# q and k of the later head pairs loaded as 32 by 32 blocks and turned by VectorE

**Profiler page.** The page is one execution under the profiler, slowest core; times in us unless marked ns, Lnnn a source line. Parts: engine busy times, 40 slices in busy tenths (PEclk is TensorE's granted clock), DMA queues, the critical chain, the costliest instruction groups (busy, mean ns, idle before and its releaser), DMA issues.

```text
span 554.9 us, 11675 instructions
## 1 busy us (share of the span) xinstructions
PE 516.1 (93%) x4770; PEld 387.5 (70%) x4770; DVE 224.7 (40%) x484; ACT 190.6 (34%) x498; POOL 101.8 (18%) x163
## 2 busy tenths in 40 slices
PE   5787788999999999999999999999999999999982
PEld 4565576887787787777777877778777788854432
DVE  3667465652546354434252617442223110140113
ACT  4655462433333333424151424323122212221012
POOL 6736204222142031212121212100000000000000
PEclk9889699999999999999999999999999999999997
DMA  9979941321123031111110210106006177599949
GB/s 187 245 164 194 297 124 40 79 52 38 47 48 84 1 89 47 43 47 43 47 44 19 71 46 1 27 1 227 1 0 238 67 271 278 216 395 397 400 168 340
DMA packets 86708, 71.07 MB, mean 128 GB/s; under 512 B 61312, under 2 KB 65920, under 8 KB 86656
## 3 DMA queue, kind: packets, MB, share of 16 engines
q1 hardware_dynamic: 86656, 70.33, 41.9%
HBM read 65.60 MB, written 4.72 MB: 127 GB/s over the span
## 4 chain that ended last, share of the span: by engine, by line
PE 84%; DVE 4%; ACT 4%; DMA 3%; issue 2%; SPq 1%; ACTq 0%; DVEq 0%
PE gateb L1022 27%; PE valb L1022 26%; PE unitb L1032 4%; DMA ktok<-in_k_dram 3%; PE unitb L1122 3%; PE gateb L1141 3%; PE unitb L1046 2%; PE unitb L1071 2%; PE unitb L919 2%; PE unitb L973 2%; PE unitb L954 2%; PE unitb L928 1%; PE unitb L938 1%; DVE w_hl L821 1%; PE unitb L960 1%
## 5 line engine op out<-in xcount | busy, mean ns | idle before, releaser
L1022 PE MATMUL gateb<-w_hl,xhl 128*128 128x512 f32 x648 | 164.2, 403 | 1.4 <-ACT xhl L641 1.4
L1022 PE MATMUL valb<-w_hl,xhl 128*128 128x512 f32 x648 | 162.5, 400 | 0.0
L1022 PEld LDWEIGHTS gateb<-w_hl,xhl 128*128 128x128 f32 x648 | 119.9, 190 | 31.1 <-issue 5.8
L1022 PEld LDWEIGHTS valb<-w_hl,xhl 128*128 128x128 f32 x648 | 118.5, 188 | 25.3 <-issue 1.4
L833 DVE SCALAR_TENSOR_TENSOR hid<-hid,valb 128x512 f32<-128x512 f32 x54 | 37.1, 686 | 119.5 <-PE valb L1022 119.5
L712 ACT ACTIVATE hid<-gateb 128x512 f32<-128x512 f32 x54 | 32.3, 597 | 152.4 <-PE gateb L1022 152.4
L1032 PE MATMUL unitb<-ident,hid 128*128 128x128 f32 x216 | 32.1, 272 | 2.6 <-DVE hid L833 2.6
L630 POOL TENSOR_TENSOR vd<-v 72x256 f32<-72x256 f32 x16 | 12.6, 790 | 116.0 <-PE unitb L954 99.0
L1032 PEld LDWEIGHTS unitb<-ident,hid 128*128 128x128 f32 x216 | 26.4, 140 | 10.1 <-issue 3.8
L641 ACT ACTIVATE hT<-unitb 128x512 f32<-128x512 f32 x54 | 31.8, 594 | 2.1 <-PE unitb L1032 2.1
L622 POOL TENSOR_TENSOR qd<-qT 128x144 f32<-128x144 f32 x16 | 8.4, 526 | 111.6 <-ACT qT L641 111.6
(11 more groups left out here) (171 smaller groups left out, 624.0 us busy)
## 6 DMA issues: line engine op xcount, KB each, us to landing
ew_low<-in_moe_w_dram SPq DMA_DIRECT2D x19, 1024.0 KB, 11.5
ew_high<-in_moe_w_dram SPq DMA_DIRECT2D x13, 1024.0 KB, 7.2
vloc<-in_v_dram SPq DMA_DIRECT2D x64, 80.0 KB, 2.5
qtok<-in_q_dram SPq DMA_DIRECT2D x32, 144.0 KB, 2.8
ktok<-in_k_dram SPq DMA_DIRECT2D x32, 144.0 KB, 2.8
v<-in_v_dram SPq DMA_DIRECT2D x16, 288.0 KB
out_dram<-outs SPq DMA_DIRECT2D x18, 256.0 KB, 3.0
xraw<-in_moe_w_out_dram SPq DMA_DIRECT2D x12, 256.0 KB, 4.4
```

The costliest lines, as they stand in the source:

```text
L1022: last = mm(bank[:, :], xhl[:, i % NX, x, kk, :], w_hl[:, c, m, w, kk, :], start=j == 0, stop=j == len(order) - 1)
```

**Starting point.**

| | before |
|---|---|
| time, median of 3 runs | 555.28 us |
| the profiled execution: its own time, its span | 556.82 us, 554.9 us |
| TensorE busy (weight loads) | 516.1 us, 93% (387.5 us, 70%) |
| VectorE, ScalarE, GpSimd busy | 224.7, 190.6, 101.8 us |
| DMA traffic | 86,708 packets, 71.07 MB, 61,312 of them under 512 B |
| chain that ended last, by engine | TensorE 84%, VectorE 4%, ScalarE 4%, DMA 3% |

**Computes.**

```python
q_d = q.reshape(B, H, Sd, 4, D).mean(axis=3)      # k_d, v_d alike; Sd = 144
out_up = np.repeat(sm_attn(q_d, k_d, v_d), 4, axis=2)
mask = np.abs(pos[:, None] - pos[None, :]) < 4
scores = scale * np.matmul(q, k.transpose(0, 1, 3, 2))
scores = np.where(mask, scores, -1e9)
out_local = softmax(scores) @ v
x = (out_up + out_local)           # -> tokens x 512
x = (sigmoid(x @ w_gate) * (x @ w_val)) @ w_out   # 2304 x 512, d_ff 1536
# then phi logits, softmax over tokens and slots, 8 experts (512 -> 1024 -> 512), combine
```

**Modification.** From pair 5 on, q and k are loaded by eight transfers for each pair instead of four. Each takes 32 features of one head for all 576 tokens and puts them on 32 partitions as 18 blocks, block j holding tokens 32j to 32j+31 on the partitions and 32 features (128 contiguous bytes) along. One VectorE transpose of 128 by 576 then transposes every 32 by 32 block where it stands in the grid, and writes `qT` or `kT`. The units Q0, Q1, K0 and K1 of these pairs are gone from TensorE and ScalarE. The scale of the pooled scores, which ScalarE's copy of q applied, moves into the two exponentials, the mask, and one more small VectorE operation on the row maxima (all pairs).

```diff
+IN_BLOCKS = 5
...
-                out += [(n, own) for n in PARTS.get(name, (name,))]
+                out += [(n, own) for n in (BLOCK_PARTS if own >= IN_BLOCKS else PARTS).get(name, PARTS.get(name, (name,)))]
...
+        q_raw = sb("q_raw", [P, NT * 2 * D], where=tokens)
+        k_raw = sb("k_raw", [P, NT * 2 * D], where=tokens)
+        qtok, ktok = [x[0:TT, :].rearrange("p (t h d) -> p t h d", t=NT, h=2) for x in (q_raw, k_raw)]
+        qblk, kblk = [x[:, 0:S] for x in (q_raw, k_raw)]
...
         def load_pair_qk(sp, g, which):
+            if g >= IN_BLOCKS:
+                for h in range(2):
+                    for e in range(D // TB):
+                        sp.dma_start(blk[h * D + e * TB:h * D + (e + 1) * TB, :].rearrange("r (j n) -> r j n", n=TB),
+                                     src[b][2 * p + h].rearrange("(j r) d -> r j d", r=TB)[:, :, e * TB:(e + 1) * TB]).then_inc(s, 16)
+                return
...
+            elif name == "Qt" and arg + 1 < PAIRS:
+                sp.wait_ge(q_turned, arg - IN_BLOCKS + 1)
+                load_pair_qk(sp, arg + 1, "q")
...
-                copy(qT[:, t0 * TT:t1 * TT], ub[:, 0:(t1 - t0) * TT], SCALE_D).then_inc(free, 1)
+                copy(qT[:, t0 * TT:t1 * TT], ub[:, 0:(t1 - t0) * TT]).then_inc(free, 1)
...
+            elif name in ("Qt", "Kt"):
...
+                dve.wait_ge(arrived, 32 * IN_BLOCKS + 64 * (arg - IN_BLOCKS + 1))
+                wait(dve, pooled, arg)
+                if arg > 0:
+                    wait_unit(dve, ("S1", arg - 1))
+                nc.vector.transpose(dst[:, :], blk).then_inc(turned, 1)
             elif name == "mxd":
...
-                                     negate=True).then_inc(maxd_done, 1)
+                                     negate=True).then_inc(maxd_step, 1)
+                dve.wait_ge(maxd_step, arg + 1)
+                nc.vector.tensor_scalar(negd[:, :], negd[:, :], SCALE_D, None, ALU.mult).then_inc(maxd_done, 1)
...
             elif name in ("S0", "S1"):
+                if arg >= IN_BLOCKS:
+                    pe.wait_ge(q_turned, arg - IN_BLOCKS + 1)
+                    pe.wait_ge(k_turned, arg - IN_BLOCKS + 1)
```

More of the change, by code:

```diff
@@ L38 @@
 PARTS = {"Q": ("Q0", "Q1", "pool_Q"), "K": ("K0", "K1", "pool_K"), "PT": ("PT0", "PT1"), "PdT": ("PdT0", "PdT1")}
+BLOCK_PARTS = {"Q": ("Qt", "pool_Q"), "K": ("Kt", "pool_K")}
 SECOND = {"S0": "S1", "PT0": "PT1", "PdT0": "PdT1", "PV0": "PV1"}
 EXTRA = ("w_hi", "w_lo", "WT", "GP", "GS")
+IN_BLOCKS = 5
 def attention_steps(turns, first, pairs):
@@ L221, in build @@
     HALF = S // 2
+    TB = P // 4
     TT = 96
@@ L317, in build @@
         tokens = ExitStack()
-        qtok = sb("qtok", [TT, NT, 2, D], where=tokens)
-        ktok = sb("ktok", [TT, NT, 2, D], where=tokens)
+        q_raw = sb("q_raw", [P, NT * 2 * D], where=tokens)
+        k_raw = sb("k_raw", [P, NT * 2 * D], where=tokens)
+        qtok, ktok = [x[0:TT, :].rearrange("p (t h d) -> p t h d", t=NT, h=2) for x in (q_raw, k_raw)]
+        qblk, kblk = [x[:, 0:S] for x in (q_raw, k_raw)]
         qT = sb("qT", [P, S], where=tokens)
@@ L434, in build @@
         norm_done = sem("norm_done")
+        maxd_step = sem("maxd_step")
         maxd_done = sem("maxd_done")
+        q_turned, k_turned = sem("q_turned"), sem("k_turned")
         sumd_step = sem("sumd_step")
@@ L512, in load_pair_qk @@
         def load_pair_qk(sp, g, which):
-            src, dst, s = {"q": (q, qtok, q_in), "k": (k, ktok, k_in)}[which]
+            src, dst, blk, s = {"q": (q, qtok, qblk, q_in), "k": (k, ktok, kblk, k_in)}[which]
             b, p = divmod(g, HP)
+            if g >= IN_BLOCKS:
[4 more added lines that the diff above has]
+                return
             for h in range(2):
@@ L602, in sync_step @@
                 load_pair_qk(sp, arg + 1, "k")
+            elif name == "Qt" and arg + 1 < PAIRS:
+                sp.wait_ge(q_turned, arg - IN_BLOCKS + 1)
+                load_pair_qk(sp, arg + 1, "q")
+            elif name == "Kt" and arg + 1 < PAIRS:
+                sp.wait_ge(k_turned, arg - IN_BLOCKS + 1)
+                load_pair_qk(sp, arg + 1, "k")
             elif name == "PV1" and arg + 1 < PAIRS:
@@ L615, in pool_step @@
                 x = name[5]
-                wait_free(gp, (x + "0", arg), (x + "1", arg))
+                if arg >= IN_BLOCKS:
+                    gp.wait_ge(q_turned if x == "Q" else k_turned, arg - IN_BLOCKS + 1)
+                else:
+                    wait_free(gp, (x + "0", arg), (x + "1", arg))
                 if x == "Q":
@@ L658, in act_step @@
                 act.wait_ge(sub_done, arg + 1)
-                nc.scalar.activation(prob[:, arg % 2, :, :], prob[:, arg % 2, :, :], ACT.Exp, scale=SCALE / SCALE_D)\
+                nc.scalar.activation(prob[:, arg % 2, :, :], prob[:, arg % 2, :, :], ACT.Exp, scale=SCALE)\
                     .then_inc(exp_done, 1)
@@ L664, in act_step @@
                 for t in range(ND):
-                    last = nc.scalar.activation(probd[:, t, :], ub[:, t * SD:(t + 1) * SD], ACT.Exp,
+                    last = nc.scalar.activation(probd[:, t, :], ub[:, t * SD:(t + 1) * SD], ACT.Exp, scale=SCALE_D,
                                                 bias=negd[:, t:t + 1], accum_out=smd[:, t:t + 1])
@@ L773, in dve_step @@
                                             ALU.subtract).then_inc(sub_done, 1)
+            elif name in ("Qt", "Kt"):
+                dst, blk, arrived, pooled, turned = {"Qt": (qT, qblk, q_in, q_pooled, q_turned),
+                                                     "Kt": (kT, kblk, k_in, k_pooled, k_turned)}[name]
+                dve.wait_ge(arrived, 32 * IN_BLOCKS + 64 * (arg - IN_BLOCKS + 1))
[3 more added lines that the diff above has]
+                nc.vector.transpose(dst[:, :], blk).then_inc(turned, 1)
             elif name == "mxd":
@@ L888, in needs @@
         def needs(name, arg):
+            if name == "S0" and arg >= IN_BLOCKS:
+                return []
             return [(x, arg) for x in {
@@ L1287, in _ @@
                     nc.gpsimd.affine_select(out=mask[rows, :], in_=mask[rows, :], compare_op=ALU.is_ge,
-                                            fill=MASKED / SCALE * SCALE_D, base=REACH, pattern=[[sign, KW]],
+                                            fill=MASKED / SCALE, base=REACH, pattern=[[sign, KW]],
                                             channel_multiplier=-sign).then_inc(mask_step, 1)
```

**Effect.** The kernel now needs 1.2% less time.

The changed kernel takes 548.17 us, the median of four runs (546.02 to 548.62); the kernel before, timed beside it, 554.71 us (552.81 to 556.22, four runs). The ratio is 0.9876, with a 95% interval of 0.9835 to 0.9917: faster by 4.6 to 9.2 us, where 12.9 us was forecast. The time lies 5.8 us above the forecast point and 0.2 us past the top of the range.

A forecast was written before the change was run, and what follows sets the result against it. The prediction took TensorE alone to bound the steady stretch: 555.3 - 13.9 (132 transposes removed) + 1 (two small head terms) = 542.4 us, within 538.5 to 548.

The forecast's parts named there:

- The direction and the mechanism: Between 150 and 250 us TensorE alone sets the time; taking transposes off it shortens the run; faster by over 0.5% 0.88.
- the saving of 13.9 us: TensorE, all 11 pairs: 132 transposes removed at 0.105 us each, 13.9 us should go.
- VectorE turn: Added VectorE transpose of 576 columns, two per pair: about 0.8 us each, perhaps twice that, beside 12 us of work.
- even a doubling: Loads of q and k: even if the DMA share of 0.21 doubled, a load issued one turn ahead lands in time.
- the feared wait for slow small packets (574 us): S0 in 11 pairs: 128-byte packets make loads exceed 25 us, 3 us wait each, giving 574 us; slower 0.07.
- The head's term: Head: pair 5's block load delaying feed-forward weights, plus one more VectorE step for pooled scores; 1 us for both.
- The first block load: Head, pair 5: stands in the queue before the feed-forward weights and may delay them by some microseconds.
- The other part of the term: Head: pooled scores of its pairs get one more dependent VectorE step; within the 1 us allowed for both.

**Why the prediction was right in direction and too large.**

The direction and the mechanism held. TensorE set the time, being busy for all of the steady stretch; taking transposes from it shortened the run, and nothing that was added made it wait there. What made the kernel faster is the ten later pairs: the stretch with their transposes, from the third block of the feed-forward layer's product on, took 262.9 us in place of 273.1, 10.2 us less, and all that follows took 188.7 us in both kernels. The term that failed was the saving of 13.9 us, 132 transposes at 0.105 us each. It was mis-sized in two ways: the first of the 11 pairs, pair 5, cost 1.9 us where 1.3 us was to be gained, and the ten others gave 10.2 us in place of 12.6.

**The first loss: pair 5's transposes stood in a wait.** The forecast counted all 11 pairs as if TensorE were busy around each. Pair 5 is the first, at 80 us, where TensorE waits for VectorE to finish the second block of the feed-forward layer's product; VectorE's list holds it until 88 us in either kernel. Without the 12 transposes the wait grew from 2.2 to 4.5 us. Behind it the granted clock was near half (0.55 over 88 to 95 us, mostly the 1.2 GHz level; 1.00 before), and the same work up to the next attention step took 7.1 us in place of 4.7. From the first to the third block of the product the pair cost 1.9 us (20.32 against 18.40), where 1.3 us was to be gained. That figure is from one execution of each kernel and is not sharp: the kernel with the later pairs' transposes doubled runs the same program up to there as the kernel before, and in its execution the clock fell too, behind a wait of 2.14 us, and the same two blocks took 1.1 us longer (19.50 us). Against that execution pair 5 cost 0.8 us.

With pair 5 left on TensorE and only the ten later pairs changed, the kernel took 544.7 us, 11.1 us less than the kernel before on the same chip, and the time from the second to the third block was as before the change (5.64 against 5.63 us). With filler matmuls put into the wait and nothing else touched, the clock stayed up, the next 12 matmuls took 3.0 us in place of 4.75, and the kernel took 545.9 us. Over four executions of each, the granted clock of the span was 0.961 to 0.973 in the two kernels with the long wait (the changed one, and one with large packets and small VectorE turns), and 0.971 to 0.975 in the two with pair 5 left or the wait filled. The Trainium skill says in "TensorE: Matmul & The Clock Gate", Part 1, that TensorE's slow clock is the default and that activity releases it. The trace agrees: the fall came with an idle time of 4.5 us, and work put into that time prevented it. How long the idle time must be stays open, as the same 2.1 to 2.2 us brought a fall in one execution and none in another.

**The price of a transpose.** The forecast divided the busy time of 24 transposes, 2.53 us, by 24. On TensorE's timeline of the kernel before, six in a row are busy for 0.66 us, but the next group starts 0.44 to 0.50 us after the first of them:

```profile
152.05 0.66 PE L919 MATMUL unitb<-ident,qtok 96*128 96x96 f32 x6
152.55 0.66 PE L919 MATMUL unitb<-ident,ktok 96*128 96x96 f32 x6
152.99 3.00 PE L1022 MATMUL gateb<-w_hl,xhl 128*128 128x512 f32 x12
```

From 152.05 to 152.99 us twelve transposes hold TensorE for 0.94 us, 0.078 each; the rest of their busy time lies under the matmuls on either side. Doing 120 transposes twice cost 9.3 us by the trace, 0.078 each. The ten later pairs gave 10.2 us, 1.02 a pair or 0.085 for each transpose, where 12.6 us was forecast. The difference between 0.078 and 0.085 fits the change-over to other matmuls: in the kernel before, 12 `gate` matmuls took 2.86 us up to the next start behind a group of transposes (102.64 to 105.50 us) and 2.72 us behind `val` matmuls (360.10 to 362.82 us). The Trainium skill warns in "Perfetto Trace Analysis", Identifying the Most-Contended Engine, that matmul busy time is no good measure of how near TensorE is to its peak, since its instructions are pipelined. In this case it misled about the price of a few instructions too: 0.105 us each by busy time, 0.078 us by their starts.

**What was added cost what was forecast, or less.** A VectorE turn took 0.75 to 0.77 us (forecast 0.8, perhaps twice that). The DMA share rose from 0.21 to 0.25, where even a doubling was allowed for. With 256-byte packets and turns of 32 columns in their place, the time behind the third block of the product was the same within 0.2 us. So the feared wait for slow small packets (574 us) did not come: no wait on q or k stands in the steady stretch.

**The head's term was smaller than 1 us, as far as it shows.** The first block load did put off the issue of the next weights, from 58.35 to 60.74 us. From the issue of pair 5's first load to the first block of the product, the two kernels with that block load took 22.00 and 22.33 us (the changed one, and the one with the filler), the four without it 21.75 to 21.89 us: 0.1 to 0.6 us for the load, by one execution of each. The other part of the term, one more VectorE step for the pooled scores of the head's pairs, can't be seen: ahead of that issue the executions differ by up to 5.4 us, and two with the same program by 1.8 us.

**The sum.** In the two profiled executions: +0.2 us up to 75 us, +1.9 us from 75 to 95 us, -10.2 us behind it, together -8.1 us (554.9 to 546.8 us). The medians differ by 6.5 us; the interval of the ratio, 4.6 to 9.2 us, holds both.

**What to carry to other kernels.**

Price the work taken from a pipelined engine by the distance from its first start to the next group's start, not by its busy time over its count. Ask of each piece whether the engine waits just behind it: what fills a wait gives nothing back when it goes, and if the longer wait lets TensorE's clock fall, the work behind it pays. So leave such a piece where it is, and change the others; here the change from the second pair on took 544.7 us, where the full one took 548.2 us beside a kernel before that was 1.1 us faster.

**What the runs showed of the hardware.**

- A float32 transpose of 96 by 96 holds TensorE for only 0.078 us in a row at the upper clock, while 24 plain float32 matmuls of 128 columns left 48 matmul records and 5.52 us, 0.23 us for each call.
- Half the clock is not always a loss: 12 matmuls ahead of a wait took 4.59 us in place of 3.0, the wait shrank from 2.2 to 0.6 us, and the time from the second to the third block of the product stayed as it was (5.64 against 5.63 us).
- The fall of the clock behind a short wait is not fixed by the program: behind 2.17 us of idle time 12 matmuls took 3.03 us at a granted clock of 1.00, behind 2.14 us, in another execution of the same program up to there, 3.60 us with the clock at 0.72 around them.
- Halving the packets from 256 to 128 bytes left the landing of a 72 KB load nearly as it was: 2.3 us against 2.1 us (median), and the DMA share at 0.25 against 0.21.
